# Mixture-of-experts stage of a three-stage kernel: tiles of 256 slots in three rounded passes, results scattered to token rows

**Trace summary.** The page is one execution under the profiler, slowest core; times in us unless marked ns, Lnnn a source line. Parts: engine busy times, 40 slices in busy tenths (PEclk is TensorE's granted clock), DMA queues, the critical chain, the costliest instruction groups (busy, mean ns, idle before and its releaser), DMA issues. The chain is left out here.

```text
span 1201.5 us, 16961 instructions
## 1 busy us (share of the span) xinstructions
PE 903.8 (75%) x5689; PEld 764.2 (64%) x5690; DVE 580.8 (48%) x1317; ACT 405.0 (34%) x721; POOL 75.0 (6%) x111
## 2 busy tenths in 40 slices
PE   0222499951223699965789999759999999999998
PEld 0222399951223599932667777548888888888887
DVE  6999935539999645505122121233333343333333
ACT  4566532334765423221012111213222323233222
POOL 1000000000000000000110010150101010000000
PEclk9766599985566799977799999969999999999999
DMA  4121211211221012164575544150110102000000
GB/s 112 66 79 60 79 41 48 53 43 40 79 79 40 1 41 53 39 209 169 198 275 172 206 145 131 39 156 2 35 44 27 53 13 67 1 27 1 27 1 27
DMA packets 45165, 89.47 MB, mean 74 GB/s; under 512 B 4288, under 2 KB 28096, under 8 KB 44704
## 3 DMA queue, kind: packets, MB, share of 16 engines
q1 hardware_dynamic: 35232, 67.66, 16.3%
q0 software_dynamic: 4224, 12.98, 4.2%
q10 hardware_dynamic: 5632, 7.87, 2.1%
HBM read 72.76 MB, written 15.73 MB: 74 GB/s over the span
## 5 line engine op out<-in xcount | busy, mean ns | idle before, releaser
L498 PE MATMUL bank<-attention 128*96 128x128 f32 x384 | 84.7, 415 | 225.2 <-ACT attention L261 136.8
L498 PEld LDWEIGHTS bank<-attention 128*96 128x96 f32 x384 | 73.4, 197 | 235.8 <-ACT attention L261 146.4
L1371 PE MATMUL bank<-dense_xT,w_in_split 128*128 128x512 f32 x864 | 214.5, 393 | 1.4 <-DVE dense_xT L1281 1.4
L1382 PE MATMUL bank<-dense_hT,w_out_split 128*128 128x512 f32 x864 | 211.6, 389 | 0.0
L1300 DVE TENSOR_TENSOR leaky<-low,bank 128x512 f32<-128x512 f32 x96 | 66.0, 688 | 248.1 <-ACT low L1335 248.1
L1371 PEld LDWEIGHTS bank<-dense_xT,w_in_split 128*128 128x128 f32 x864 | 162.1, 189 | 35.2 <-DVE dense_xT L1281 1.8
L1382 PEld LDWEIGHTS bank<-dense_hT,w_out_split 128*128 128x128 f32 x864 | 162.0, 188 | 34.5 <-DVE dense_hT L1303 0.8
L1335 ACT ACTIVATE low<-bank 128x512 f32<-128x512 f32 x96 | 57.4, 598 | 276.1 <-PE bank L1371 276.1
L549 PE MATMUL bank<-attention 96*96 96x96 f32 x512 | 85.9, 249 | 0.2
L551 PE MATMUL bank<-attention 96*96 96x96 f32 x512 | 85.2, 248 | 0.0
L1181 DVE TENSOR_SCALAR expert_hT<-bank 128x128 f32<-128x128 f32 x64 | 18.6, 291 | 118.5 <-PE bank L1123 118.2
(11 more groups left out here) (173 smaller groups left out, 1228.8 us busy)
## 6 DMA issues: line engine op xcount, KB each, us to landing
w_even<-in_moe_w SPq DMA_DIRECT2D x8, 1536.0 KB, 10.1
w_odd<-in_moe_w SPq DMA_DIRECT2D x8, 1536.0 KB, 9.3
attention<-in_a_re SPq DMA_DIRECT2D x16, 288.0 KB, 2.9
attention<-in_a_im SPq DMA_DIRECT2D x16, 288.0 KB, 3.2
attention<-in_v POOLq DMA_DIRECT2D x16, 288.0 KB, 4.8
attention<-in_k SPq DMA_DIRECT2D x16, 288.0 KB, 3.6
attention<-in_q SPq DMA_DIRECT2D x16, 288.0 KB, 3.9
x_rows<-attention ACTq DMA_DIRECT2D x16, 288.0 KB, 2.6
```

What stands on the lines that cost most here:

```text
L498: ins = nc.tensor.transpose(psT[n % 4][:D2, i * P:(i + 1) * P], tile[:, (j % NB) * TPB + i].rearrange("p c d -> p (c d)"), ident)
L1371: ins = nc.tensor.matmul(psH[g % 3], W_in[:, a, k, f * P:(f + 1) * P], xT[:, n % 2, b, k], start=(k == 0 and (a, b) == SPLIT[0]), stop=(k ...
L1382: ins = nc.tensor.matmul(psO[m], W_out[:, a, f, m * P:(m + 1) * P], hT[:, g % HR, b], start=(f == 0 and (a, b) == SPLIT[0]), stop=(f == KF ...
```

**Starting point.**

| what | value |
| --- | --- |
| time, median of 3 runs | 1203.02 us |
| the profiled execution, its own time | 1203.06 us |
| its span | 1201.5 us |
| TensorE busy in the span | 903.8 us (75%) |
| VectorE, ScalarE, GpSimd busy | 580.8, 405.0, 75.0 us |
| routing block, first load issued to last VectorE operation | 519.3 to 573.7 us |
| expert block, first transpose to last copy of a result | 578.7 to 776.6 us, 16 tiles (2 of each expert) |
| stretch 584 to 777 us: TensorE busy, granted clock | 176.56 of 193 us, 0.99 |
| stretch 574 to 584 us: TensorE busy, granted clock | 4.24 of 10 us, 0.50 |
| weight load of one dense matmul (128x128), mean | 188 ns |
| last indirect gather of the expert block, median to landing | 3.9 us |

**Reference program.**

```python
x = attn_out.transpose(0, 2, 1, 3).reshape(3072, 384)
do_compute = x @ w_skip > 0                 # about half of the tokens
logits = x[do_compute] @ w_gate             # [.., 8]
e_idx = argmax(logits); gate_w = softmax(logits)[e_idx]
for e in range(8):
    mask = e_idx == e
    h = maximum(xc[mask] @ w1[e], 0)        # w1[e]: 384 x 1024
    y[mask] = gate_w[mask] * (h @ w2[e])    # w2[e]: 1024 x 384
out[do_compute] = xc + y
h = out @ w_in                              # w_in: 384 x 2048
result = maximum(0.01 * h, h) @ w_out       # w_out: 2048 x 384
```

**Modification.** A tile has 256 slots. Expert weights are loaded raw and split by ScalarE (rounded copy) and VectorE (subtraction), an eighth beside each hidden block of the expert before; the first expert's weights are split during routing by ScalarE and GpSimd. All expert matmuls run three rounded passes. The results are scattered by GpSimd to the token rows of `y_rows`, which routing clears; the dense block loads them with a plain DMA. The dense block's `w_in` is split during the last expert, `w_out` during the first 512 tokens of the dense block.

```diff
+PAIR = 2 * TILE
 def slots_of(n_tokens, n_experts):
-    return n_tokens // TILE + n_experts - 1
+    return n_tokens // PAIR + n_experts - 1
 ...
 # routing
-            for tile, src in zip(mem["w_even"], (w1, w2)):
-                sp.dma_start(tile, src[0]...).then_inc(ahead["experts"], 16)
-            sp.dma_start(mem["w_in_raw"]..., w_in...).then_inc(ahead["w_in"], 16)
+            for n, (tile, src) in enumerate(zip(expert_layers(mem["w_raw"], DM), (w1, w2))):
+                sp.dma_start(tile, src[0].rearrange("(k p) n -> p k n", p=P)).then_inc(s_raw[n], 16)
+            sp.wait_ge(s_zero, 1)
+            sp.dma_start(y_dram.rearrange("(i p) n -> p i n", p=TILE), zero...broadcast_to([P, NT, DM])).then_inc(s_clear, 16)
+            sp.wait_ge(s_clear, 16)
 ...
+            for c in range(SPLITS):                      # GpSimd
+                raw, high, low = split_part(mem["w_raw"], mem["w_split"][0], c)
+                pool.wait_ge(s_high, c + 1)
+                nc.gpsimd.tensor_tensor(low, raw, high.bitcast(F32), ALU.subtract)
 ...
             nc.scalar.activation(cand, cand, ACT.Exp).then_inc(s_exp, 1)
+            for c in range(SPLITS):
+                ...
+                nc.scalar.copy(high, raw).then_inc(s_high, 1)
 ...
+            nc.vector.tensor_scalar(order_i[:, 1, 0:NS], order_parts[:, 0], float(N), None, ALU.add)
+            nc.vector.tensor_scalar(order_parts[:, 1], order_parts[:, 0], 0.0, float(N), ALU.is_lt, ALU.mult)
+            nc.vector.tensor_tensor(order_i[:, 0, 0:NS], order_parts[:, 0], order_parts[:, 1], ALU.add)
 # experts
+            def scatter(tile):
+                nc.gpsimd.tensor_copy(numbers[:, 1], order[:, 1, bass.ds(tile * 2, 2)]).then_inc(s_target, 1)
+                pool.wait_ge(s_target, tile + 1)
+                pool.wait_ge(s_yc, tile + 1 + START)
+                pool.sem_inc(s_seen, 1)
+                for r in range(2):
+                    nc.gpsimd.indirect_dma_start(
+                        out=y_dram, out_offset=bass.IndirectOffsetOnAxis(ap=numbers[:, 1, r:r + 1], axis=0),
+                        in_=yo[:, r], in_offset=None, ...).then_inc(s_st, 16)
+                pool.wait_ge(s_st, tile * 32 + 32)
+                pool.sem_inc(s_gone, 1)
+            with pool.Fori(0, used) as tile:
+                pool.wait_ge(s_tr, tile * len(TB) + len(TB))
+                gather(tile + 1)
+                scatter(tile)
 ...
+            for e in range(E - 1):                       # SyncE
+                last = sp.value_load(bounds[0:1, e + 1:e + 2], min_val=1, max_val=NS)
+                for n in range(2):
+                    sp.wait_ge(s_wl[n], last * (SPLITS // 2))
+                    if e + 2 < E:
+                        load(n, e + 2)
+                        continue
+                    ...                                  # w_in takes the raw tile's place
 ...
                         for k in range(KD):
-                            ins = nc.tensor.matmul(psH[f % 4], W1[half][:, k, f * P:(f + 1) * P], xT[:, k], ...)
+                            for a, b in SPLIT:
+                                ins = nc.tensor.matmul(psH[f % 4], W1[a][:, k, f * P:(f + 1) * P], xT[:, b, k], ...)
 ...
-                        ins = nc.tensor.matmul(psY, hT[:, b], W2[half][:, b], start=(b == 0), stop=(b == KF - 1))
+                        for r in range(2):
+                            for a, b in SPLIT:
+                                ins = nc.tensor.matmul(psY[:, r], hT[:, b, m, r * P:(r + 1) * P], W2[a][:, m], ...)
 ...
+                for f in range(KF):                      # ScalarE
+                    act.wait_ge(s_h, tile * KF + f + 1)
+                    nc.scalar.activation(hT[:, 0, f], psH[f % 4], ACT.Relu).then_inc(s_hh, 1)
+                    raw, high, low = split_part(raw_w, splits[(e + 1) % 2], f)
+                    ...                                  # waits for the raw weights' load
+                    nc.scalar.copy(high, raw).then_inc(s_wh, 1)
+                x_high(tile + 1)
+                act.wait_ge(s_gone, tile + START)
+                act.wait_ge(s_y, tile + 1)
+                nc.scalar.copy(yo, psY).then_inc(s_yc, 1)
 ...
+                for f in range(KF):                      # VectorE
+                    dve.wait_ge(s_hh, tile * KF + f + 1)
+                    nc.vector.scalar_tensor_tensor(hT[:, 1, f], psH[f % 4], 0.0, hT[:, 0, f].bitcast(F32),
+                                                   ALU.max, ALU.subtract).then_inc(s_hl, 1)
+                    raw, high, low = split_part(raw_w, splits[(e + 1) % 2], f)
+                    dve.wait_ge(s_wh, tile * KF + f + 1)
+                    nc.vector.tensor_tensor(low, raw, high.bitcast(F32), ALU.subtract).then_inc(s_wl[f // (SPLITS // 2)], 1)
+                x_low(tile + 1)
 # dense
-                    nc.gpsimd.indirect_dma_start(out=Y[:, i], ..., in_=sorted_y_dram, ...)
                 sp.dma_start(X, xv[:, n * TG:(n + 1) * TG]).then_inc(s_x, 16)
+                sp.dma_start(Y, yv[:, n * TG:(n + 1) * TG]).then_inc(s_x, 16)
 ...
+            for f in range(EARLY):                       # EARLY = 4; the other 12 in the first group's steps
+                split_high(f)                            # ScalarE; split_low(f) on VectorE
 ...
+                if n == 0:
+                    pe.wait_ge(s_wl, f + 1)
```

More of the change, by code:

```diff
@@ L940, in _ @@
             dve.wait_ge(s_dve, steps(1))
-            nc.vector.tensor_scalar(count, before[:, :, NT - 1], float(TILE - 1), None, ALU.add).then_inc(s_dve, 1)
+            nc.vector.tensor_scalar(count, before[:, :, NT - 1], float(PAIR - 1), None, ALU.add).then_inc(s_dve, 1)
             dve.wait_ge(s_dve, steps(1))
@@ L987, in _ @@
             nc.vector.tensor_scalar(tiled[:, :, 0], here, own_row[:, 0:1], None, ALU.mult)
-            nc.vector.tensor_tensor(tiled[:, :, 1], here, row[:, 0:NT].unsqueeze(2).broadcast_to([P, NT, NS]), ALU.mult)
+            nc.vector.tensor_scalar(back, row[:, 0:NT], float(-NT), None, ALU.add).then_inc(s_dve, 1)
+            dve.wait_ge(s_dve, steps(1))
+            nc.vector.tensor_tensor(tiled[:, :, 1], here, back.unsqueeze(2).broadcast_to([P, NT, NS]), ALU.mult)
             for n in range(3):
@@ L996, in _ @@
             dve.wait_ge(s_dve, steps(1))
-            nc.vector.scalar_tensor_tensor(order.bitcast(I32)[:, 0:NS], order_parts[:, 1], float(TILE), order_parts[:, 0],
-                                           ALU.mult, ALU.add)
-def experts(nc, w1, w2, w_out, x_dram, sorted_y_dram, mem, psum, sem, ahead):
+            nc.vector.scalar_tensor_tensor(order_parts[:, 0], order_parts[:, 1], float(TILE), order_parts[:, 0],
+                                           ALU.mult, ALU.add).then_inc(s_dve, 1)
@@ new lines, in _, with split_part @@
+            dve.wait_ge(s_dve, steps(1))
+            nc.vector.tensor_scalar(order_i[:, 1, 0:NS], order_parts[:, 0], float(N), None, ALU.add)
+            nc.vector.tensor_scalar(order_parts[:, 1], order_parts[:, 0], 0.0, float(N), ALU.is_lt, ALU.mult).then_inc(s_dve, 1)
+            dve.wait_ge(s_dve, steps(1))
+            nc.vector.tensor_tensor(order_i[:, 0, 0:NS], order_parts[:, 0], order_parts[:, 1], ALU.add)
+SPLITS = 8
+def split_part(raw, split, c):
+    at = raw.shape[1] // SPLITS
+    part = slice(c * at, (c + 1) * at)
+    return raw[:, part], split[:, 0, part], split[:, 1, part]
@@ L1003, in experts, with expert_layers @@
+def expert_layers(weights, dm):
+    half = weights.shape[1] // 2
+    return (weights[:, 0:half].rearrange("p (k n) -> p k n", k=dm // P),
+            weights[:, half:].rearrange("p (k n) -> p k n", n=dm))
+def experts(nc, w1, w2, w_in, w_out, x_dram, y_dram, mem, psum, wide_psum, sem):
     E, DM, F = w1.shape
     KD, KF = DM // P, F // P
-    NS = sorted_y_dram.shape[0] // TILE - 1
-    order, numbers, zero = mem["order"].bitcast(U32), mem["numbers"].bitcast(U32), mem["zero"]
-    W1, W2 = zip(mem["w_even"], mem["w_odd"])
@@ L1010, in experts @@
[L1010 to L1015, removed]
+    NS = slots_of(x_dram.shape[0], E)
+    order, numbers = mem["order"].bitcast(U32), mem["numbers"].bitcast(U32).rearrange("p (c r) -> p c r", c=2)
@@ new lines, in experts @@
+    order = order.rearrange("p (c j) -> p c j", c=2)
+    raw_w, splits = mem["w_raw"], mem["w_split"]
+    raws = expert_layers(raw_w, DM)
+    layers = [[expert_layers(t[:, a], DM) for a in range(2)] for t in splits]
+    raw_in, HALF = raw_w.rearrange("p (k n) -> p k n", k=KD), w_in.shape[1] // 2
+    xin = mem["expert_x"].rearrange("p (r n) -> p r n", r=2)
+    yo = mem["expert_y"].rearrange("p (r n) -> p r n", r=2)
+    xT = mem["expert_xT"].rearrange("p (c k t) -> p c k t", c=2, k=KD)
+    hT = mem["expert_hT"].rearrange("p (c k t) -> p c k t", c=2, k=KF)
@@ L1016, in experts @@
     ident, bounds = mem["identity"], mem["tile_bounds"].bitcast(I32)
-    psT, psY, psH = psum[0][:, 0:DM], psum[1][:, 0:DM], [b[:, 0:TILE] for b in psum[2:6]]
+    TB = [(0, 2), (2, KD)]
```

(159 more changed lines are left out.)

97 lines of the change are left out of this document (51 added, 46 removed).

**Forecast.** The prediction took TensorE to set the expert block's pace. From 1203 us it summed - 46 (expert block) + 4 (routing) + 3 (first tile) + 4 (last scatter) - 6 (way to dense matmuls) = 1162; stalls made it 1165, range 1150 to 1186.

**Effect.** New time over old: 0.9756, so faster.

The changed kernel takes 1174.02 us (median of 4 runs, 1172.46 to 1176.24) against 1203.4 us before (4 runs): ratio 0.9756, 95% interval 0.9732 to 0.9779, so 2.4% or 29.4 us faster. The profiled execution's span is 1174.6 us against 1201.5 us, 26.9 us less; that execution of the changed kernel was the longest of its four (1176.24 us), so it shows a little less than the medians.

| stretch | before, us | after, us | difference |
| --- | --- | --- | --- |
| start to the first load of routing | 519.3 | 518.0 | -1.3 |
| routing, to the last VectorE operation | 54.4 | 67.5 | +13.1 |
| from there to the first transpose of an expert tile | 5.0 | 10.6 | +5.6 |
| to the end of the last copy of an expert result | 197.9 | 150.7 | -47.2 |
| to the first dense matmul | 20.4 | 22.0 | +1.6 |

What follows compares the result with a forecast made beforehand.

Steps and rivals of the forecast that it cites:

- what is given back: Outside the expert block's tiles: routing 4 us, the first tile's two gathers and conversions 3 us, the last scatter 4 us.
- the 3 us that it allowed for stalls: Small stalls of splits and weight loads, taken to bring the sum of 1162 us to 1165 us.
- The end of an expert: Expert block: 18.4 us per expert against 24.3 (16 tiles spread over 195 us), some of the old time at expert boundaries.
- The cost of narrow rounded matmuls: Expert block: 120 ns for 256 columns and 173 ns for 384, each with 13 ns on top; 8.6 + 8.3 us per tile.
- The strongest other way: Expert block: narrow matmuls wait for 188 ns weight loads, 39 us more in 8 tiles, ending at 1205; chance of slower 0.05.
- The splitting stays hidden: Expert block: per hidden block, ScalarE's casts and VectorE's subtractions plus one pass stay below 1.4 us, while TensorE takes 2.1 us.
- Routing: More VectorE steps, ScalarE casts after the exponential, GpSimd subtractions behind them and the clearing of y add 4 us.
- The first tile: Start of the expert block: the first tile needs two gathers and two conversions, adding 3 us.
- The way to the dense block: Last result copy to dense matmuls, 20.9 us before: the last scatter adds 4 us, dropping four gathers and last split saves 6.
- The dense block: The dense block itself, after the expert block, was claimed to stay as it was.

**Why the prediction held, and where its terms missed.**

The prediction, 1165 us in a range of 1150 to 1186, held the measured 1174.02 us. TensorE did set the pace of the expert block, and the saving there came as forecast, though two fifths of it had no reason given. Three terms of what is given back were too small, by about 15 us together (9 in routing, 2.6 at the first tile, 3.6 on the way to the dense block); the 3 us that it allowed for stalls covered part of that.

**The main cause.** The expert block is bound by TensorE (busy for 142.84 of 147 us in the changed kernel), and the change made it 47.2 us shorter (197.9 to 150.7 us), because TensorE streams fewer columns and no longer stops between experts. Two parts were isolated, each undone alone. With one plain float32 matmul in place of three rounded ones on the same 256-slot tiles, the kernel took 28.1 us more (1202.07 us). With only TensorE's wait at the end of each expert put back, it took 19.3 us more (1193.29 us). The two add to 47.4 us, about what the block lost, though they were not undone together, and the larger tile has a small part of its own that no run isolates: with plain matmuls a tile of 256 slots took 21.34 us, two old tiles of 128 slots 21.88 us.

**The end of an expert, counted but not explained.** The prediction removed 24.3 us per expert, the block's time spread over its tiles, where two tiles of 10.94 us are 21.9 us. The other 2.4 us per expert, 19 us in all, lay at the changes of expert; it said neither what caused them nor why the change would remove them. The cause was TensorE's wait for its own last result at the end of each expert, which the change dropped; put back, it cost 19.3 us. So this part of the saving was right by its size, not by a reason. (Its 5.9 us per expert also make 47 us over 8 experts, not 46.)

**The cost of narrow rounded matmuls, right.** The prediction scaled the 512-column matmul of the dense block (2.04 us for nine) to 120 ns for 256 columns and 173 ns for 384. Measured: 118 ns and 175 ns, which is the columns at 2.4 GHz plus 11 and 15 ns. Its tile of 18.4 us came at 18.1 us on average, its saving of 46 us at 47.2 us. Stalls inside the block were 2.9 us, near the 3 us allowed, but they were waits for the next tile's gather and not for splits or weight loads.

**The strongest other way, refuted.** It was that narrow matmuls wait for a weight load of 188 ns. The loads' records still last 188 ns in the mean, yet matmuls, each with a load of its own, start 118 ns apart; so loads overlap the matmuls, and their records overlap one another. The Trainium skill, page "TensorE: Matmul & The Clock Gate", section "Step-by-step: what each phase is for", says that the next tile's weights load while the current matmul runs; the trace agrees, by the 118 ns.

**The splitting stays hidden, right.** ScalarE's cast and pass take 0.83 + 0.39 us and VectorE's 0.96 + 0.41 us, within the 1.4 us estimated, in a TensorE step of 2.11 us.

**Routing, mis-sized: 4 us predicted, 13.1 us measured.** The prediction counted GpSimd's subtractions for the first expert's weights only as work that follows ScalarE's casts. As such they cost nothing: they ended at 573.96 us, and routing at 585.51 us. What it left out is that they hold up VectorE: beside them operations of 8 to 192 columns lasted 1.6 to 1.9 us instead of 0.17 to 0.56 us, on the chain that ends routing. Without the subtractions the kernel took 1163.97 us, 10.1 us less, and routing was 11.7 us shorter (55.8 against 67.5 us). The other 1.4 us of the 13.1 are new and wider operations.

**The first tile, mis-sized: 3 us predicted, 5.6 us measured to the first transpose.** The prediction counted a second gather and two conversions, and these cost 2.3 us: 1.4 us are left before the first transpose when the loads are held back, and the conversions add 0.9 us behind it (from first transpose to first matmul of a hidden block 2.85 us, before 1.96 us), inside the block's 150.7 us. Left out was that the changed kernel also issues 6 MB of weight loads at the same moment, where the old one waited for its first two gathers; the second gather was used 7.6 us after its issue began, and 3.4 us after it with the loads held back. The loads thus made the first transpose 4.2 us later. With them held back the kernel took 1171.39 us, 2.6 us less, and as the two intervals overlap, this gain of the whole kernel is likely but not shown.

**The way to the dense block, mis-sized: 2 us less predicted (a scatter of 4 us against a saving of 6), 1.6 us more measured.** From the end of the last copy to the next block took 8.1 us, against 5.2 us before, so the scatter cost 3.0 us net of the split and store that it replaced. Its second half is issued 1.3 us after its first, and the next block starts 5.9 us after that issue; in the last 3 us of these no DMA engine moves anything, and no run shows what they go to. The saving on the other side was the term that failed: from the block's start to the first dense transpose it was 1.4 us (10.1 to 8.8 us), since the first row waits for the 768 KB plain load of y, 6.1 us from its issue, where the first gather had been used 3.4 us after its own. This part is read from the two traces; no experiment isolates it.

**The dense block, predicted unchanged, +1.3 us.** In its first 10 us the mean granted clock was 0.70 against 0.84 before, so more of them passed at 1.2 GHz, and it was 1.00 after that in both kernels. The 16 pieces of `w_out`, split in part beside the first 512 tokens, did not hold TensorE up: it was busy for 9.98 of these 10 us.

**What to carry to other kernels.**

Where TensorE is busy throughout a stage, count columns times passes and add one fixed cost per matmul taken from a wider one in the same trace; that gave the time of a tile within 0.3 us (18.4 us predicted, 18.1 measured). Work moved to GpSimd, though hidden by its own time, must be checked against VectorE's chain in the same microseconds: here it cost no GpSimd time that mattered and still 10 us. A wait that an engine does only to tell another engine something empties its own queue: here 2.5 us per change of expert on average, and over the kernel two thirds of the gain of the cheaper passes.

**What the runs showed of the hardware.**

- A GpSimd subtraction of 128x768 float32 lasts 1.8 us; while eight of them ran, VectorE operations of 8 to 192 columns that read SBUF lasted 1.57 to 1.91 us (one, started right behind another, 0.34 us), and two copies out of PSUM stayed at 0.34 us.
- Rounded float32 matmuls start 118, 175 and 227 ns apart for 256, 384 and 512 columns at the full clock, 11 to 15 ns over their columns; two plain float32 ones of 384 columns take 1.29 us, 0.65 us each, where four times 384 columns at 2.4 GHz are 0.64 us.
- With TensorE's wait put back, it was idle for 1.77 to 1.94 us at each of seven changes of expert. After three of them (idle 1.80, 1.80 and 1.87 us) the mean granted clock of the next 4 us was 0.57 to 0.60, so most of them passed at 1.2 GHz, and 27 matmuls took 4.97 us; after the four others it stayed at 1.00 and they took 3.4 us. The same pause does not always cost the same.
- The second of two indirect gathers of 128 rows, beside 6 MB of plain loads, was used 7.6 us after its issue began; with these loads held back, 3.4 us after it.
